# When the weight pieces are loaded: all behind one another at the start, or in turn behind the values of the first four chunks

**Profile.** The page is one execution under the profiler, slowest core; times in us unless marked ns, Lnnn a source line. Parts: engine busy times, 40 slices in busy tenths (PEclk is TensorE's granted clock), DMA queues, the critical chain, the costliest instruction groups (busy, mean ns, idle before and its releaser), DMA issues.

```text
span 611.9 us, 13654 instructions
## 1 busy us (share of the span) xinstructions
PE 597.7 (98%) x5684; PEld 544.7 (89%) x5684; DVE 393.7 (64%) x638; ACT 300.2 (49%) x643; POOL 140.3 (23%) x144
## 2 busy tenths in 40 slices
PE   8788999999999999999999999999999999999997
PEld 5767889888999999999999999999999999999996
DVE  5459978779655597553884638955559734386334
ACT  4448765348433284433664325844428533274421
POOL 6441142330352112511006223025100230000200
PEclk9579999999999999999999999999999999999999
DMA  8980041121302302220122032030210200010001
GB/s 243 371 274 0 4 163 39 39 84 36 112 6 77 97 25 76 78 56 21 45 78 77 3 109 85 28 105 23 77 44 2 77 1 1 2 44 1 1 1 44
DMA packets 15228, 40.51 MB, mean 66 GB/s; under 512 B 2112, under 2 KB 8128, under 8 KB 15168
## 3 DMA queue, kind: packets, MB, share of 16 engines
q1 hardware_dynamic: 15168, 39.65, 20.5%
HBM read 34.92 MB, written 4.72 MB: 65 GB/s over the span
## 4 chain that ended last, share of the span: by engine, by line
PE 88%; DVE 6%; issue 3%; DMA 1%; POOL 1%; ACT 1%; SPq 0%; DVEq 0%; ACTq 0%
PE att_hid L477 17%; PE att_hid L478 17%; PE att_hid L479 16%; PE acc L477 8%; PE acc L479 8%; PE acc L478 8%; PE att_hid L550 2%; PE att_hid L569 2%; PE sc_ps L495 2%; PE att_hid L596 2%; PE sc_ps L520 1%; DVE conv_sb L1031 1%; DMA rk<-rk_t 1%; DVE conv_sb L1029 1%; DVE conv_sb L1037 1%
## 5 line engine op out<-in xcount | busy, mean ns | idle before, releaser
L1079 DVE SCALAR_TENSOR_TENSOR ring_lo<-att_hid,ring_hi 128x440 fp32r<-128x440 f32 (+1 forms) x84 | 51.1, 613 | 109.4 <-ACT ring_hi L819 109.0
L477 PE MATMUL acc<-ring_hi,w_hi 128*128 128x440 f32 (+1 forms) x280 | 101.3, 362 | 0.0
L479 PE MATMUL acc<-ring_hi,w_lo 128*128 128x440 f32 (+1 forms) x280 | 101.2, 361 | 0.0
L478 PE MATMUL acc<-ring_lo,w_hi 128*128 128x440 f32 (+1 forms) x280 | 100.8, 360 | 0.0
L819 ACT ACTIVATE ring_hi<-att_hid 128x440 fp32r<-128x440 f32 (+1 forms) x84 | 44.6, 533 | 110.1 <-PE att_hid L479 110.1
L477 PE MATMUL att_hid<-x_hi,w_hi 128*128 128x440 f32 (+1 forms) x252 | 94.1, 374 | 0.3 <-DVE raw_n L1013 0.2
L478 PE MATMUL att_hid<-x_lo,w_hi 128*128 128x440 f32 (+1 forms) x252 | 91.5, 363 | 0.0
L479 PE MATMUL att_hid<-x_hi,w_lo 128*128 128x440 f32 (+1 forms) x252 | 91.1, 362 | 0.0
L1167 POOL TENSOR_TENSOR raw_n<-raw_n,c 128x384 f32<-128x384 f32 x20 | 19.4, 968 | 219.1 <-DVE c L1005 219.1
L477 PE MATMUL att_hid<-xt_hi,w_hi 128*128 128x442 f32 (+1 forms) x162 | 59.4, 367 | 2.5 <-ACT conv_sb L786 2.3
L479 PE MATMUL att_hid<-xt_hi,w_lo 128*128 128x442 f32 (+1 forms) x162 | 58.9, 363 | 0.0
(11 more groups left out here) (155 smaller groups left out, 1141.1 us busy)
## 6 DMA issues: line engine op xcount, KB each, us to landing
raw_n<-rkv_n SPq DMA_DIRECT2D x20, 576.0 KB, 3.8
rk<-rk_t SPq DMA_DIRECT2D x22, 448.0 KB, 4.1
w_raw<-weights SPq DMA_DIRECT2D x10, 768.0 KB, 14.6
out<-x SPq DMA_DIRECT2D x18, 220.0 KB, 2.2
v_turned<-v_odd SPq DMA_DIRECT2D x22, 96.0 KB, 4.1
first_rk<-rk_t SPq DMA_DIRECT2D x2, 448.0 KB, 8.5
raw_n<-rkv_n SPq DMA_DIRECT2D x2, 384.0 KB, 6.4
first_raw_n<-rkv_n SPq DMA_DIRECT2D x2, 384.0 KB, 10.4
```

The lines of the kernel that those rows point to most:

```text
L477: mm(ps, lh, rh, start=start, stop=False)
L478: mm(ps, lh, rl, start=False, stop=False)
L479: return mm(ps, ll, rh, start=False, stop=stop)
L1079: stt(ring_lo[:, tile % RING, 0:n], hid[f % 2][:, 0:n], 0.0, f32_of(ring_hi[:, tile % RING, 0:n]), ALU.max, ALU.subtract).then_inc(dve_fl, 1)
```

**Old kernel.**

| | before |
|---|---|
| median of 3 runs | 613.47 us (612.38 to 615.79) |
| the profiled execution's own time | 614.04 us |
| its span in the profile | 611.9 us |
| TensorE busy | 597.7 us, 98% of the span |
| VectorE busy | 393.7 us, 64% |
| ScalarE busy | 300.2 us, 49% |
| GpSimd busy | 140.3 us, 23% |
| read from HBM | 34.92 MB |
| fetched by the queues of kind "instruction" | 60 packets, 0.86 MB |

**Computes.**

```python
for t in range(S):                                  # attention, state (B, H, D, D)
    cur = einsum('bhd,bhe->bhde', u * k[t], v[t])
    y[t] = einsum('bhd,bhde->bhe', r[t], state + cur)
    state = w * state + einsum('bhd,bhe->bhde', k[t], v[t])
x = y.transpose(0, 2, 1, 3).reshape(B, S, 384)
h = maximum(x @ w_in, 0)                            # 384 -> 1024
conv = sum(conv_w[j] * h shifted by j - 1 tokens)   # 3 taps, zero padding
x = (h * sigmoid(conv)) @ w_out                     # 1024 -> 384
xn = (x - mean(x)) / sqrt(var(x) + 1e-6) * g_ln
out = x + maximum(xn @ w_ch1, 0) @ w_ch2            # 384 -> 1536 -> 384
```

**Modification.** The list of SyncE for the first unit gets a new step, `valued`, that waits until TensorE has finished the values of that many chunks (`pe_y`). The inputs of chunks 0 to 3 are issued with no weight piece among them; `in0` is issued behind the values of one chunk, `c1_0` and `in1` behind those of two, `out0` and the inputs of chunk 4 behind those of three, and the rest behind those of four. `c1_1` now stands ahead of `c1_2`, and the three results of unit 0 are stored in the order 0, 1, 2.

```diff
 SP_FIRST = [
     ("small", "w"), ("load_t", 0), ("small", "const"), ("load_n", 0), ("load_t", 1), ("load_t", 2), ("load_n", 1),
-    ("load_v", 0), ("small", "g"), ("load_t", 3), ("load_v", 1), ("load_n", 2), ("load_w", "in0"), ("load_v", 2),
-    ("load_n", 3), ("load_w", "c1_0"), ("small", "cw"), ("load_v", 3), ("load_w", "in1"), ("load_w", "out0"),
-    ("load_w", "out1"), ("load_w", "c2_0"), ("loads", 4), ("loads", 5), ("load_w", "c1_2"), ("small", "u"),
-    ("load_w", "c2_1"), ("load_w", "c1_1"), ("loads", 6), ("load_w", "c2_2"), ("loads", 7), ("loads", 8),
-    ("results", 1), ("results", 2), ("results", 0)]
+    ("load_v", 0), ("small", "g"), ("load_t", 3), ("load_v", 1), ("load_n", 2), ("load_v", 2), ("load_n", 3),
+    ("load_v", 3), ("valued", 1), ("load_w", "in0"), ("small", "cw"), ("valued", 2), ("load_w", "c1_0"),
+    ("load_w", "in1"), ("valued", 3), ("load_w", "out0"), ("loads", 4), ("valued", 4), ("load_w", "out1"),
+    ("load_w", "c2_0"), ("loads", 5), ("load_w", "c1_1"), ("small", "u"), ("load_w", "c1_2"), ("load_w", "c2_1"),
+    ("loads", 6), ("load_w", "c2_2"), ("loads", 7), ("loads", 8), ("results", 0), ("results", 1), ("results", 2)]
...
+            def valued(chunks):
+
+                sp.wait_ge(pe_y, chunks)
+
```

More of the change, by code:

```diff
@@ L450, in _ @@
             each_unit(SP_PLAN, {"loads": loads, "results": results, "load_t": load_t, "load_n": load_n, "load_v": load_v,
-                                "load_w": load_w, "small": load_small}, SP_FIRST)
+                                "load_w": load_w, "small": load_small, "valued": valued}, SP_FIRST)
             for k in range(KT):
```

**Forecast.** TensorE was taken to bound the kernel, through the four chunks early and from 130 us on. Pauses of 5.3 us plus clock made some 10 us at most; 6 were counted on, giving 607.5 us, between 602.5 and 613.

**After the run.** Change in run time: -0.34%.

| | before | after |
|---|---|---|
| median | 614.36 us (612.38 to 615.79, 20 runs) | 612.21 us (609.75 to 614.07, 20 runs) |
| ratio to before | | 0.9966, 95% interval 0.9954 to 0.9977 |
| the profiled execution's own time | 614.04 us | 610.85 us |
| its span | 611.9 us | 608.8 us |
| VectorE busy | 393.7 us | 394.4 us |

The kernel is faster by 0.34%, 2.15 us by the medians, where 6 us were forecast. The two profiled executions stand 3.1 us apart (611.9 and 608.8 us of span), and they tell where the time went.

What follows compares the result with a forecast made beforehand.

Steps and rivals of the forecast that it cites:

- the first one: Opening step: TensorE is busy 477.34 of 481 us from 130 us, so almost any time change before unit 0 stays.
- The gain ahead of unit 0: First 40 us, chain through four chunks on TensorE: some 10 us at most from pauses and clock, 6 us counted on.
- the clock: Granted clock 0.50 after the early pause; recovery would save 2.5 us from 18 to 25 us, about as much next.
- the first pause: TensorE stands 3.25 us amid chunk 2's scores, read as instructions queueing behind weights; should shrink rather than vanish.
- the second pause: TensorE stands 2.04 us in the middle of a later block, read as its instructions queueing behind the weights.
- The strongest way to a slower kernel: Unit 0's start: pauses stay, conversions of `in1` and `out0` before the first convolution come 3 us late, 616.5 us; slower 0.10.
- weights coming late: Ahead of unit 0: the weights themselves should not be late, as `in0` is first needed after chunk 3.

**Why the prediction was right ahead of unit 0 and wrong on the total.**

The forecast was 607.5 us, 6 us under the kernel before. The kernel took 612.21 us, 2.15 us under it.

**The step that failed is the first one: that almost any time won before unit 0 stays in the total.** It was argued from TensorE being busy for 477.34 of 481 us behind 130 us. Between lies the stretch from the first Relu of unit 0 to the scores of chunk 4, where VectorE and not TensorE is the chain, and the change reaches into it. GpSimd's six products on the inputs of chunks 4 and 5 all fell beside VectorE's convolution and centring, because the inputs of chunk 5 and the constant `u` now follow held-back weights, and because the convolution itself starts 6.2 us sooner. Two-input VectorE instructions beside these products took twice their time (a centring step 1.50 us in place of 0.75). The stretch grew from 25.5 to 28.4 us. With the six products cut to 8 of 384 columns it took 24.1 us in both kernels, so they cost 1.4 us before and 4.3 us after. This is the main cause of the small outcome: 6.2 us won, 2.9 us given back to GpSimd beside VectorE. With the products cut the kernel after took 607.6 us, and the kernel before 612.7.

**The gain ahead of unit 0 was counted at 6 us and measured at 6.2, but it is made up otherwise, so the match is in part luck.** The first Relu of unit 0 starts at 37.16 us in place of 43.35. The prediction took two pauses of TensorE in the middle of blocks (3.25 and 2.04 us) for instructions queueing behind weights, expected something from each, and priced the clock at 2.5 us in the window from 18 to 25 us and about as much in the next 6 us. Measured: nothing at the first pause, 2.04 us at the second, nothing from the clock from 18 to 25 us (0.50 in both kernels), and the rest, some 4 us, nearly all behind 25 us and mostly from blocks at the higher clock (0.91 in place of 0.50 from 25 to 31 us; the first two column means took 1.10 us in place of 2.00).

**The second pause did hang on the queues.** It is gone when the queues are mostly idle from 20 to 25 us. It is back, at 1.49 us, with all weights let go behind the values of the first chunk, and gone again when only two pieces are issued among the first inputs. The packets of instructions fit: in the three traces with the second pause TensorE goes on 2.6 to 2.8 us after the start of a 16 KB packet, and where the packet passed by 25.0 us there is no pause. That it was the instructions and not something else in the full queues is read from these times. By the Trainium skill, page "Runtime: NRT & Kernel Launch", section "Instruction fetch mechanics", an engine's instructions are refilled in blocks of 16 KiB over a DMA queue that its sequencer drives. The trace agrees, with 45 packets and 0.74 MB, 16 KB each. The same section of the Trainium skill has the cost of crossing such a block mostly hidden. Here it stood open for 2.04 us, and the measurement decides.

**The first pause was not behind the weights.** The prediction had it shrink. It did, from 3.25 to 0.31 us, but TensorE went on at 18.35 us in place of 18.34. The packet ahead of it started at 15.7 us before and at 15.9 us after, although in the kernel after the first weight piece was issued only at 15.0 us: the inputs of the first chunks filled the queues by themselves (share 1.00 from 12 to 18 us). TensorE only came to the place later, as it ran the work ahead of it at the lower clock (0.53 in place of 0.88 from 12 to 18 us). Why the clock fell sooner there is not shown. Nor does the clock follow the pauses: with `in0` and `c1_0` issued early there was no second pause, TensorE was busy without a gap from 18 to 31 us, and the clock stayed at 0.50.

**The profiled execution flatters the change.** It leaves 3.1 us, the medians 2.15. The 20 runs of the kernel after scatter by 4.3 us, with mean granted clocks from 0.979 to 0.991. The six at 0.983 or less have a median of 613.4 us, the fourteen above it 611.3. So the clock part of the gain seems not to be had in every execution. What decides it was not tried.

**The strongest way to a slower kernel** was named as late conversions of `in1` and `out0` ahead of the first convolution. In the kernel after they come in time. The price is real all the same: with the inputs of chunk 4 put ahead of `in1` and those of chunk 5 ahead of `out0`, the first convolution step started 5.2 us later, about 2 us of it for `out0` and 3.1 us because TensorE itself came later to unit 0, and the kernel took 613.0 us. On weights coming late the prediction named `in0`, needed after chunk 3. `c1_0` is needed sooner, by TensorE's column means near 29 us: TensorE stood for 0.23 us ahead of them in the kernel after, and for 1.40 us in this run.

**What to carry to other kernels.**

A load that is moved back moves whatever consumes the loads queued behind it: follow each of them to the engine that wakes, and ask what that engine will run beside. Time won on one engine stays in the total only if no stretch behind it grows; look for the stretches where another engine is the chain, as a busy share from further on does not show them. Where an engine stops in the middle of a block with no wait in the code, look at how full the DMA queues are when its packet of instructions passes, and when that is: a pause that shrinks brings nothing if the engine goes on at the same time.

**What the runs showed of the hardware.**

- Beside GpSimd products that read two operands from SBUF, VectorE instructions with two SBUF operands took twice as long: 1.50 us in place of 0.75 for 128x512, 1.31 to 1.40 in place of 0.68 for 128x440. GpSimd's own took 1.46 us in place of 1.00. By the Trainium skill, page "SBUF — State Buffer", section "Who interferes with whom", a VectorE instruction with two SBUF inputs contends with a GpSimd instruction that reads SBUF, and the port pair that they share is locked exclusively. The traces agree that they slow one another: 1.50 us beside 1.46 us.
- Which side pays differs. In the kernel before, a GpSimd product beside two long `w_lo` subtractions took 3.34 us, and the subtractions took 1.75 and 1.67 us, as without it. With the inputs of chunks 4 and 5 issued early, a product took 2.55 us and the subtraction beside it 2.37 us. Beside the short instructions both sides were longer.
- TensorE was busy for 13.00 of 13 us, with small attention products, and its granted clock stayed at 0.50 all the while (18 to 31 us, with `in0` and `c1_0` issued early).
- TensorE went on 2.4 to 2.8 us after the start of a 16 KB packet of instructions, at ten pauses in seven traces. That it stood for this packet is inferred from the times.
- A piece of 768 KB took 14.6 us from issue to landing (median) in the kernel before and 7.5 us in the kernel after, at the same total of 40.51 MB.
